# The second expert layer written transposed into an on-chip tile sorted by expert, and the last feed-forward run in that order

**Profile.** The page is one execution under the profiler, slowest core; times in us unless marked ns, Lnnn a source line. Parts: engine busy times, 40 slices in busy tenths (PEclk is TensorE's granted clock), DMA queues, the critical chain, the costliest instruction groups (busy, mean ns, idle before and its releaser), DMA issues.

```text
span 802.1 us, 11428 instructions
## 1 busy us (share of the span) xinstructions
PE 757.7 (94%) x4141; PEld 623.4 (78%) x4141; DVE 441.2 (55%) x704; ACT 358.2 (45%) x544; POOL 233.0 (29%) x225
## 2 busy tenths in 40 slices
PE   4899999999999995799999999869999999999998
PEld 3677777777777763799999999748888888888886
DVE  5677777877787788456665555533443223222222
ACT  2454656665455552255665555432332323232223
POOL 3257676576767671321211111100000000000000
PEclk9999999999999998699999999979999999999999
DMA  5764445444444302656656765180010100010001
GB/s 119 198 184 107 97 102 118 122 96 113 109 112 97 87 11 79 229 188 214 203 206 216 256 229 196 50 315 2 0 53 1 52 1 1 1 52 1 1 0 53
DMA packets 70035, 85.68 MB, mean 107 GB/s; under 512 B 42191, under 2 KB 44239, under 8 KB 69488
## 3 DMA queue, kind: packets, MB, share of 16 engines
q1 hardware_dynamic: 64656, 74.69, 31.8%
q0 software_dynamic: 2560, 7.34, 2.9%
q10 hardware_dynamic: 2784, 3.18, 1.1%
HBM read 58.76 MB, written 13.63 MB: 90 GB/s over the span
## 4 chain that ended last, share of the span: by engine, by line
PE 87%; ACT 4%; DVE 4%; issue 2%; DMA 2%; POOL 1%; SPq 0%; POOLq 0%; ACTq 0%; DVEq 0%
PE score_ps L1450 11%; PE score_ps L1452 11%; PE score_ps L1451 11%; PE out_pair L1452 7%; PE out_pair L1451 7%; PE out_pair L1450 7%; PE score_ps L1265 4%; PE out_pair L1318 4%; PE out_pair L1320 4%; PE out_pair L1319 4%; PE out_pair L1342 3%; ACT probs L729 3%; PE score_ps L1294 3%; PE prep_ps L1251 2%; PE score_ps L1302 2%
## 5 line engine op out<-in xcount | busy, mean ns | idle before, releaser
L631 POOL TENSOR_TENSOR probs_lo<-probs,probs_hi 128x768 fp32r<-128x768 f32 x60 | 109.3, 1855 | 90.0 <-ACT probs_hi L733 90.0
L1450 PE MATMUL score_ps<-w_hi,h_hi 128*128 128x512 f32 x320 | 126.2, 394 | 0.3 <-DVE h_lo L1214 0.3
L1452 PE MATMUL score_ps<-w_hi,h_lo 128*128 128x512 f32 x320 | 124.7, 390 | 0.0
L1451 PE MATMUL score_ps<-w_lo,h_hi 128*128 128x512 f32 x320 | 124.5, 389 | 0.0
L1207 DVE SCALAR_TENSOR_TENSOR gated<-tclip,out_pair 128x512 f32<-128x512 f32 x48 | 33.0, 688 | 145.4 <-ACT tclip L862 145.4
L1450 PE MATMUL out_pair<-xT_hi,w_hi 128*128 128x512 f32 (+1 forms) x320 | 112.2, 351 | 0.0
L1452 PE MATMUL out_pair<-xT_hi,w_lo 128*128 128x512 f32 (+1 forms) x320 | 110.9, 347 | 0.0
L1451 PE MATMUL out_pair<-xT_lo,w_hi 128*128 128x512 f32 (+1 forms) x320 | 110.9, 347 | 0.0
L862 ACT ACTIVATE tclip<-out_pair,three 128x512 f32<-128x512 f32 x48 | 33.1, 690 | 146.5 <-PE out_pair L1452 146.5
L945 DVE TENSOR_REDUCE rowmax<-score_ps 128x1 f32<-128x768 f32 x96 | 88.7, 951 | 14.8 <-PE score_ps L1265 14.4
L1152 DVE TENSOR_TENSOR w_lo<-w_raw,w_hi 128x1024 fp32r<-128x1024 f32 x72 | 85.9, 1222 | 18.5 <-ACT w_hi L743 18.2
(11 more groups left out here) (185 smaller groups left out, 1307.5 us busy)
## 6 DMA issues: line engine op xcount, KB each, us to landing
w_raw<-in_moe_w SPq DMA_DIRECT2D x32, 1024.0 KB, 9.4
w_raw<-in_moe_w_in SPq DMA_DIRECT2D x4, 1024.0 KB, 7.5
w_raw<-in_moe_w_out SPq DMA_DIRECT2D x4, 1024.0 KB, 12.5
qk_raw<-in_q SPq DMA_DIRECT2D x16, 192.0 KB, 3.7
qk_raw<-in_k SPq DMA_DIRECT2D x16, 192.0 KB, 3.9
v_raw<-in_v SPq DMA_DIRECT2D x16, 192.0 KB, 2.5
k_pair<-q_ext SPq DMA_DIRECT2D x16, 192.0 KB, 3.1
k_pair<-qk_lo SPq DMA_DIRECT2D x16, 192.0 KB, 3.3
```

The costliest lines, as they stand in the source:

```text
L631: g.tensor_tensor(probs_lo[:, kc, :], probs[:, kc, :], probs_hi[:, kc, :].bitcast(F32), ALU.subtract).then_inc(lo_done_p, 1)
L1450: mm(out_tile, lhs[0], rhs[0], start=first, stop=False)
L1451: mm(out_tile, lhs[0], rhs[1], start=False, stop=False)
L1452: return mm(out_tile, lhs[1], rhs[0], start=False, stop=last)
```

**Starting point.**

| | before |
|---|---|
| median of 3 runs | 805.74 us |
| span of the profiled execution | 802.1 us |
| PE busy | 757.7 us (94%) |
| PEld (weight loads) busy | 623.4 us (78%) |
| DVE busy | 441.2 us (55%) |
| ACT busy | 358.2 us (45%) |
| POOL busy | 233.0 us (29%) |
| PE's share of the chain that ended last | 87% |

**Reference program.**

```python
# 1: attention, masked to equal hash buckets: (2, 8, 768, 64) -> x, 1536 x 512
# 2: top-1 mixture of experts, 8 experts, capacity 384
expert_idx = np.argmax(x @ w_gate, axis=1)       # gate_w: the softmax value of it
...                                              # disp[e, place] = x[i], the first 384 of an expert kept
h = np.maximum(np.einsum('ecd,edf->ecf', disp, w1), 0.0)   # 512 -> 1024
y = np.einsum('ecf,efd->ecd', h, w2)                       # 1024 -> 512
out[i] = gate_w[i] * y[expert_idx[i], pos[i]]              # 0 for a row not kept
# 3: feed-forward on all 1536 rows
h = x @ w_in                                     # 512 -> 2048
g = h * np.clip(h + 3.0, 0.0, 6.0) / 6.0
return g @ w_out                                 # 2048 -> 512
```

**Patch.** Three things are changed together.

- The second expert layer is made transposed: `w2` is the stationary operand (128 columns of it at a time) and the hidden layer (256 slots) is moved. Four tiles of 128 x 256 come out per expert in place of two of 128 x 512. VectorE multiplies them by the gates, which now lie along the free dimension (a tile `gate_b`, filled once by a store to HBM and a broadcast load), and writes them into `y_all`, an on-chip tile with the tokens of expert 0 first, then those of expert 1, and so on; where an expert begins is read into a register.
- The feed-forward reads its groups from `y_all` (ScalarE copies the high part, VectorE makes the low part). The scatter of expert rows, the load of rows and the transposes are gone. A sort of the tokens by expert is worked out on VectorE before the last expert, with one chain of 12 matmuls in the feed-forward.
- The output rows are in expert order, and GpSimd scatters each tile of 128 rows to its tokens; the earlier clearing of rows in HBM goes to `out`.

```diff
@@ SyncE
+            sp.wait_ge(r_slots, 1)
+            sp.dma_start(gate_rows.rearrange("e t p -> p (e t)"), slot_gate[:, :, :].rearrange("p e t -> p (e t)"),
+                         allow_slow_non_contiguous=True).then_inc(gate_out, 16)
+            sp.wait_ge(x_stored, 16 * HEADS)
+            sp.wait_ge(gate_out, 16)
+            sp.dma_start(gate_b[:, :].rearrange("p (e n) -> p e n", n=MS),
+                         gate_rows.rearrange("e t p -> e (t p)")[:, 0:MS].unsqueeze(0).to_broadcast([P, E, MS])).then_inc(gate_b_in, 16)
...
-            load_group(0)
-            for s in range(LOADS):
-                load_part(1, s, w_out_loads[s, :, :, :], raw_in[s])
-            for g in range(1, NG):
-                sp.wait_ge(t_full, g * DC)
-                load_group(g)
-            for g in range(NG):
-                store_group(g)
+            with sp.If_eq(flag, 0):
+                next_loads(E - 1, 1, lambda s: w_out_loads[s, :, :, :])
@@ GpSimd
-            for e in range(E):
-                if e + 3 < E:
-                    gather_tiles(e + 3)
-                send_rows(e)
+            g.memset(y_all[:, :, :].rearrange("p j n -> p (j n)"), 0.0).then_inc(y_zeroed, 1)
+            for e in range(3, E):
+                gather_tiles(e)
...
+            pool.wait_ge(targets, 1)
+            for n in range(NT):
+                pool.wait_ge(o_copied, n + 1)
+                g.indirect_dma_start(out=out, out_offset=bass.IndirectOffsetOnAxis(ap=target_i[:, n:n + 1], axis=0),
+                                     in_=rows_out[n % GTT], in_offset=None, bounds_check=N - 1,
+                                     oob_is_err=False).then_inc(o_sent[n % GTT], 16)
@@ ScalarE
-                for st in range(MT):
-                    act.wait_ge(y_full, e * MT + (st + 1))
-                    if e:
-                        act.wait_ge(y_sent[st], e * 16)
-                    a.activation(rows_out[:, st, :], y_ps[st], ACT.Copy, scale=slot_gate[:, e, st:st + 1]).then_inc(y_copied, 1)
+            def group_hi(g, j, done):
+                cols = slice(g * GT, (g + 1) * GT)
+                a.activation(yT_hi[g % 2][:, j * GT:(j + 1) * GT], y_all[:, j, cols], ACT.Copy).then_inc(done, 1)
...
+            for j in range(DC):
+                act.wait_ge(y_copied, (E - 1) * DC + j + 3)
+                group_hi(0, j, t_hi)
@@ VectorE
+            def keep_rows(e, dc, first):
+                dve.wait_ge(y_full, e * DC + (dc + 1))
+                v.tensor_tensor(y_all[:, dc, bass.ds(first, MS)], y_ps[dc % 2][:, 0:MS], gate_b[:, e * MS:(e + 1) * MS],
+                                ALU.mult).then_inc(y_copied, 1)
...
-                for c in range(CHUNKS // 2, CHUNKS):
-                    chunk_lo(e + 1, 1 - side, c)
+                if e == 0:
+                    firsts()
+                    dve.wait_ge(y_zeroed, 1)
+                    dve.wait_ge(gate_b_in, 16)
+                first = dve.value_load(first_i[0:1, e:e + 1], min_val=0, max_val=N)
+                for dc in range(DC):
+                    chunk_lo(e + 1, 1 - side, CHUNKS // 2 + dc)
+                    keep_rows(e, dc, first)
+                    if last:
+                        group_lo(0, dc, t_hi, dc + 1, t_lo)
...
+            for e in range(E - 1):
+                expert(e, e % 2)
+            sort_tokens()
             expert(E - 1, 1, last=True)
@@ TensorE
-                for st in range(MT):
-                    pe.wait_ge(y_copied, e * MT + (st + 1))
+                for dc in range(DC):
+                    pe.wait_ge(y_copied, e * DC + (dc + 1))
                     for fc in range(FC):
...
-                        ins = product(y_ps[st], parts((h_hi, h_lo), slice(col, col + P)),
-                                      parts(w, slice(wcol, wcol + DM)), fc == 0, fc == FC - 1)
+                        wcol = DC * F + fc * DM + dc * P
+                        ins = product(y_ps[dc % 2][:, 0:MS], parts(w, slice(wcol, wcol + P)),
+                                      parts((h_hi, h_lo), slice(fc * MS, (fc + 1) * MS)), fc == 0, fc == FC - 1)
                     ins.then_inc(y_full, 1)
...
+            def sort_rows():
+                pe.wait_ge(s_hot, 1)
+                for t in range(NT):
+                    last = mm(sorted_ps, sorted_hot[:, t, :], sorted_token[:, t, :], start=t == 0, stop=t == NT - 1)
+                last.then_inc(sorted_full, 1)
...
-                if fc in TURNS and g < NG - 1:
-                    if fc == TURNS[0]:
-                        pe.wait_ge(yr_in, 16 * (g + 2))
-                    turn_group(g + 1, TURNS.index(fc))
...
-            pe.wait_ge(yr_in, 16)
-            for j in range(DC):
-                turn_group(0, j)
             pe.wait_ge(wlo_done, (E + 1) * CHUNKS)
             for s in range(NG * FC2):
                 gate_in_group(s)
+                if s == SORT_AT:
+                    sort_rows()
                 if s:
                     out_of_group(s - 1)
```

More of the change, by code:

```diff
@@ L75, in hashed_attention_moe_kernel @@
     assert len(TURNS) == DC and N % GT == 0 and FC2 % HR == 0
+    YC = N + MS
+    SORT_AT = 2
+    LAST_EXTRA = float(YC - P)
+    assert ST == MT + 1 and N + P <= YC and GTT == DC and NG >= 2
     q_v = q.rearrange("b h (p c) d -> (b h) p (c d)", p=P)
@@ L121, in hashed_attention_moe_kernel @@
         hidden_end = top[0]
-        xT_hi = [at(f"xT_hi{i}", [P, DC * GT], F32R) for i in range(2)]
-        xT_lo = [at(f"xT_lo{i}", [P, DC * GT], F32R) for i in range(2)]
-        rows_out = at("rows_out", [P, GTT, DM], F32)
+        xT_hi = [at(f"xT_hi{i}", [P, DC * MS], F32R) for i in range(2)]
+        xT_lo = [at(f"xT_lo{i}", [P, DC * MS], F32R) for i in range(2)]
+        rows_at = top[0]
         rows_in = at("rows_in", [P, 2 * MT * DM], F32)
-        tclip = at("tclip", [P, 2, GT], F32)
-        gated = at("gated", [P, 2, GT], F32)
+        gate_b = at("gate_b", [P, E * MS], F32)
+        groups_end = top[0]
+        top[0] = hidden_end
+        yT_hi, yT_lo = [], []
+        for i in range(2):
+            yT_hi.append(at(f"yT_hi{i}", [P, DC * GT], F32R))
+            yT_lo.append(at(f"yT_lo{i}", [P, DC * GT], F32R))
+        assert top[0] == groups_end
+        top[0] = rows_at
+        place_of = at("place_of", [P, B, C, E], F32)
+        sorted_steps = at("sorted_steps", [P, NT, NT + 1], F32)
+        sorted_reached = at("sorted_reached", [P, NT, NT + 1], F32)
+        assert top[0] <= rows_at + 4 * DM
+        top[0] = rows_at + 4 * DM
+        sorted_hot = at("sorted_hot", [P, NT, P], F32R)
+        assert top[0] <= rows_at + 8 * MT * DM
+        top[0] = groups_end
+        y_all = at("y_all", [P, DC, YC], F32)
+        tclip = [y_all[:, i, 0:GT] for i in range(2)]
+        gated = [y_all[:, 2 + i, 0:GT] for i in range(2)]
+        rows_out = [y_all[:, tt, GT:GT + DM] for tt in range(GTT)]
+        assert GT >= DM
         end = nc.sbuf_usable_end
@@ L305, in hashed_attention_moe_kernel @@
         r_crowded = sem("r_crowded")
+        gate_out = sem("gate_out")
+        gate_b_in = sem("gate_b_in")
+        y_zeroed = sem("y_zeroed")
+        s_step = sem("s_step")
+        s_steps = sem("s_steps")
+        s_hot = sem("s_hot")
+        sorted_full = sem("sorted_full")
+        targets = sem("targets")
         raw_in = [sem(f"raw_in{i}") for i in range(LOADS)]
@@ L587, in _ @@
                 step(g.memset(padded[:, :, 0:4, :], 0.0))
+            for padded in (kept, kept_2, kept_4):
+                step(g.memset(padded[:, 0:5], 0.0))
             step(g.memset(blend[:, :, :], 0.0))
@@ L843, in _ @@
                         a.activation(w_hi[1][:, cols], w_raw[1][:, cols], ACT.Copy).then_inc(more_whi, 1)
[L844 removed]
+                    act.wait_ge(more_turned, e + 1)
                     a.activation(xT_hi[0][:, 0:DM], turn_ps[0][:, 0:DM], ACT.Copy).then_inc(more_xhi, 1)
                     for fc in range(FC):
[L847 removed]
+                        act.wait_ge(more_h, e * FC + (fc + 1))
                         a.activation(h_hi[:, fc * P:(fc + 1) * P], h_ps[fc % HB][:, 0:P], ACT.Relu).then_inc(more_hhi, 1)
[L849 to L857, removed]
+                act.wait_ge(more_added, E)
+                for j in range(DC):
+                    group_hi(0, j, more_split_hi)
             def clip_low(s):
                 act.wait_ge(g_full, s + 1)
[L862 removed]
+                a.activation(tclip[s % 2], g_ps[s % 2], ACT.Relu, bias=three[:, :]).then_inc(g_clip, 1)
             def gated_hi(s):
@@ L886, in _ @@
                 if fc in TURNS and g < NG - 1:
-                    group_turned(g + 1, TURNS.index(fc))
+                    if g == 0 and fc == TURNS[0]:
+                        act.wait_ge(sorted_full, 1)
+                    group_hi(g + 1, TURNS.index(fc), t_hi)
             out_rows(NG - 1)
@@ L1162, in hidden_lo, with sort_step, firsts @@
                                               ALU.max, ALU.subtract)
+            def sort_step(ins, n):
```

(87 more changed lines are left out.)

136 lines of the change are left out of this document (68 added, 68 removed).

**Forecast.** TensorE was taken to bound the kernel where the change acts. Terms of minus 17.5 and plus 10.7 us gave about minus 7 us, so 799.0 us, with a range from 793.5 to 807.

**Effect.** Slower: a run takes 0.51% more time than it did.

| | before | new |
|---|---|---|
| median | 805.59 us (4 runs, 805.16 to 806.2) | 809.07 us (4 runs, 806.65 to 811.88) |
| ratio to before | | 1.0051, 95% interval 1.0032 to 1.0069 |
| span of the profiled execution | 802.1 us | 804.9 us |
| PE busy | 757.7 us | 759.5 us |

The new kernel is slower by half a per cent, where about 799 us was forecast. Its four runs spread over 5 us and those of the kernel before over 1 us, but that difference did not repeat: in a second set on another occasion the new kernel gave 810.1 us, spread over 2 us, and 1.0068 (1.0051 to 1.0084), and the 17 runs of the kernel before there spread over 3.7 us. The profiled execution is the one of the fastest run, 806.65 us.

The account below looks back on a forecast made before the run.

Parts of the forecast that it names:

- in the first expert the products may wait for the gates: First expert: products may wait for gates, which now go through HBM behind weight loads; plus 1.5 us.
- the unlikely case: Gate transfer and tile clearing hold first expert's second layer up some 10 us; slower by over 0.2% given 0.14.
- a scatter at the end in place of stores: Kernel's end: four GpSimd scatters issued in a row, some 1 us each, replace plain stores; plus 1.5 us.
- The gap between the experts and the feed-forward: Between last expert product and first feed-forward product: almost all of the 14.7 us gap goes; minus 14 us.
- The transposes inside the feed-forward: Feed-forward groups 1 and 2: 8 sets of transposes of 0.44 us go; minus 3.5 us.
- the sort matmuls: 12 added TensorE matmuls for the sort, at 0.11 us, the time of a transpose; plus about 1.2 us.
- The narrower products of the second layer: Second expert layer: 96 matmuls of 256 columns replace 48 of 0.227 us; 0.6 us per expert, plus 5 us.
- The sort on VectorE: Before the last expert: about 25 short VectorE instructions may hold up its low halves; plus 1.5 us.
- The rival of the forecast: Gates and clearing delay first expert some 10 us, sort delays last 4 or 5; near 809 us; slower: 0.14.
- the clearing of the tile: First expert's second layer: clearing the on-chip tile, together with the gate transfer, holds it up by some 10 us.

**Why the prediction was wrong.**

The forecast was 799 us, faster, with a range from 793.5 to 807; the kernel took 809.07 us against 805.59 before. The waits were named, and the sizes of two terms were wrong.

- **The failed step: "in the first expert the products may wait for the gates, plus 1.5 us".** This is the main cause of the measured loss. The gates are now needed along the free dimension, and travel through HBM: a store of 3072 single 4-byte values, 18.1 us, then a broadcast load, 7.7 us. TensorE stood still for 6.6 us in the profiled execution (9.7 and 11.0 us in two others with the same store) and then ran about 24 products at the lower clock, 2.2 us more. Those two make 8.8 us there, in the fastest of the four runs; by the ratios to the kernel before, the store's form was worth 1.4 to 1.5% of 805 us, 11 to 12 us. The execution of the new kernel with the wait of 9.7 us bears that out: its expert stage was 203.5 us, and 192.2 with the gates turned, 11.2 less. Of the 6.6 us, about 2.2 lie behind the landing, where VectorE loads a register and splits a weight chunk first. Shown by one change: with the gates turned by TensorE first and stored in rows of 512 bytes, all else as in the new kernel, the time was 796.96 us beside 804.25 for the kernel before (ratio 0.9914 in place of 1.0051). I had the pieces in hand, "thousands of 4-byte pieces", and put the 10 us into the unlikely case; no row of the kernel before had such a transfer, and I priced it from nothing.
- **The second term off: a scatter at the end in place of stores, "plus 1.5 us".** It cost 4.2 us: 7.4 us from the last product to the end in place of 3.2. One engine issues the four scatters 1.28 us apart, while the tiles come 0.7 us apart: 2.6 us, where 1.5 had been put down for all. The last scatter then landed 2.7 us after its issue, near the 2.4 us that were assumed, and 0.7 more than a plain store. What had no term is the end: 1.4 us pass from the landing to the end of the span, 0.5 with plain stores, because the DRAIN at the end of GpSimd's program is through only 1.2 us after the landing. With plain stores in the scatter's place the tail was 3.2 us again and the time about 5 us lower.
- **The gap between the experts and the feed-forward, "minus 14 us": right.** It went from 14.7 to 1.8 us. What is left is VectorE's queue, where the last weight chunk stands behind a split; another order cut it to 0.5 to 0.8 us, with no gain that the time shows.
- **The transposes inside the feed-forward, minus 3.5, and the sort matmuls, plus 1.2: right.** The feed-forward became 2.3 us shorter, and the 12 matmuls of the sort stand in the trace for 1.3 us.
- **The narrower products of the second layer, plus 5 us: right.** The kernel before, with only that made in 256 columns, took 809.23 us in place of 804.25, and its expert stage 192.5 us in place of 187.2. With the gates turned, the new kernel's expert stage is 5.0 us longer than before.
- **The sort on VectorE, plus 1.5 us: too much.** It ran from 509.2 to 513.9 us, and TensorE had no wait for it.

With the two sizes as the profile has them, 8.8 for 1.5 and 4.2 for 1.5, the sum of the forecast, minus 6.8, comes to plus 3.2 us; the profile shows plus 2.8, the rest being the sort's 1.5 that did not come and the 1.1 by which the gap fell short of 14.

The rival of the forecast, 809 us, hit the measured 809.07 us, in part by luck. Its wait of some 10 us for the gates is what came (6.6 to 11.0). Its other two parts did not: the clearing of the tile held nothing up, and TensorE had no wait for the sort, put at 4 or 5 us; the scatters' 4.2 us, which it did not have, stood in their place. With the gates turned, the last low halves moved ahead and the last output products made tile by tile, the kernel took 796.58 us, 1% under the kernel before (ratio 0.9895, interval 0.9877 to 0.9912): the change was sound, and the way of its gates was not.

What stays open: why the wait varies from 6.6 to 11.0 us between executions; what a store of single values costs by its number and by what stands beside it (half of the values took 14.1 us behind two megabytes of weights and 14.2 us without them, all of them 16.2 us ahead of the weights); and what a wait for the gates behind the weight chunk would give.

**What to carry to other kernels.**

A change that turns a layout also turns the small operands that go with it: 12 KB of scales moved value by value cost 8.8 us in the profiled execution, two thirds of the 12.9 us that closing the gap brought. Turn it on TensorE, where a 128 x 24 tile is one transpose, and send rows. Before putting a scatter at the very end, count its issues on one engine against the rate at which the tiles come, and add what the issuing engine needs behind the landing, 1.2 us here. And when TensorE is otherwise never idle, a stop can cost its own length and then the time at the lower clock: those of 3.7 and 6.6 us did, the one of 1.8 us did not. A wait belongs directly ahead of the instruction that needs it, not ahead of other work of the same engine.

**What was not expected of the hardware.**

- The single-value store holds up others: with it in front, the loads behind it passed at 55 GB/s or less for about 14 us, where they go at 277 to 395 GB/s ahead of it.
- Splitting the store in halves did not halve it: 1536 values took 14.1 us and 3072 values 17.8 to 20.2 us behind the same two megabytes, and the second 1536, with only a broadcast of 512 KB ahead, 14.2 us.
- A stop of 6.6 us was followed by 5 us of products at 0.213 us in place of 0.12, and behind one of 3.7 us the granted clock was 0.50 from 370 to 372 us. Behind the stop of 1.8 us ahead of the feed-forward it stayed at 1.00 (520 to 540 us).
- A scatter of 128 rows of 2 KB landed 2.7 to 2.8 us after the start of its issue at all twelve places where the new kernel makes one, the last included. But where it is the last work of the program, the DRAIN of GpSimd is through only 1.2 us after the landing, so that the end of the span comes 4.15 us after the issue; a plain store landed after 2.0 us and the span ended 0.5 us later.
